# Convolution of two of four batches: seven taps on VectorE in place of banded products on TensorE

### What is the reference?

```python
def _attn_ref(x, weight):                 # x (4, 4224, 192), weight (8, 7)
    w = softmax(weight)                   # over the seven taps
    x_pad = np.concatenate([np.zeros((B, 6, D)), x], axis=1)
    x_unf = x_pad[:, idx, :].reshape(B, S, K, H, group)   # idx = s + k, 8 heads of 24 channels
    return np.einsum('hk,bskhg->bshg', w, x_unf).reshape(B, S, D)

def _moe_ref(x, U, V, w_ch1, w_ch2):      # U (4224, 32), V (32, 4224)
    h = xt @ U @ V                        # xt: x with tokens last
    u = x + h.transpose(0, 2, 1)
    return u + np.maximum(u @ w_ch1, 0.0) @ w_ch2          # 192 -> 768 -> 192

def _moe2_ref(x, w_ch1, w_ch2):
    mixed = np.real(np.fft.fft(np.fft.fft(x, axis=1), axis=2))
    u = x + mixed
    un = (u - mean) / np.sqrt(var + 1e-06)                 # over the channels
    return u + np.maximum(un @ w_ch1, 0.0) @ w_ch2
# result: _moe2_ref(_moe_ref(_attn_ref(x)))
```

### Which lines change?

For batches 2 and 3 the host lays the input out as token rows with six zero tokens ahead, and one DMA loads 39 consecutive tokens (33 and the six before them) into each partition. For each of the eight heads ScalarE makes the first tap, and VectorE six more as scalar_tensor_tensor over 128 x 792 elements, the last of which writes back into the rows. They stand at the ends of the slots that TAP_SLOTS names: batch 2 from block 4 to block 18, batch 3 from block 31 to block 40. One DMA stores the rows, ScalarE and GpSimd split them as before, and the low-rank sum uses U in the new order of tokens, with 33 tiles in place of 35. Batches 0 and 1 are as before.

```diff
+BANDED = 2
+WIDE = [(0, 9), (9, 8), (17, 8), (25, 8)]
+TAP_START = (4, 31)
+TAP_SLOTS = {n: (4, 4, 5, 5) if n % 2 == 0 else (1, 1, 4, 4, 5, 5) for n in range(4, 9)}
+TAP_SLOTS.update({9: (5,), 10: (4, 4, 5, 5), 11: (2, 3, 4, 5), 12: (2, 4, 5)})
+TAP_SLOTS.update({n: (4, 5) for n in range(13, 20)})
+TAP_SLOTS.update({n: (4, 4, 5, 5) if n % 2 else (1, 1, 4, 4, 5, 5) for n in range(33, 42)})
+TAP_SLOTS.update({31: (4, 5), 32: (1, 2, 3, 4, 5, 5), 33: (1, 2, 3, 4, 5, 5)})
...
+def token_rows(x):
+
+    return np.concatenate([np.zeros((x.shape[0], PAD, D), x.dtype), x], 1)
...
+        xq = sb("xq", [128, N2 + PAD, D], F32)
...
+        uq = sb("uq", [128, N2, 2 * R], F32R)
+        acc = sb("acc", [128, 2, N2, HD], F32)
+        tapq = sb("tapq", [128, H, K], F32)
...
-            if c == 2:
-                spots = [(n0, 1), (n0 + 9, 1), (n0 + 10, 1), (n1, 1), (n1 + 1, 1), (n1 + 1, 3), (n1 + 2, 3), (n1 + 3, 1)]
-                stores = [(n0 + 9, 3), (n1, 3), (n1 + 1, 5), (n1 + 3, 3)]
-                loads = [(n0 - NB + 7, 1), (n0 - NB + 9, 1), (n0 + 10, 1), (n1 + 1, 1)]
-                parts = [(n0 + 9, 5), (n1, 5), (n1 + 2, 1), (n1 + 3, 5)]
-                t_last[(n1 + 4, 3)] = c
-            else:
-                spots = [(n0 + k, 1) for k in range(1, 9)]
-                stores = [(n0 + k, 3) for k in (2, 4, 6, 8)]
-                loads = [(n0 - NB + 2, 5), (n0 - NB + 4, 1), (n0 + 3, 1), (n0 + 5, 1)]
-                parts = [(n0 + k, 5) for k in (2, 4, 6, 8)]
-                t_last[(n0 + 9, 1)] = c
+            if c >= BANDED:
+                first = n0 + 9 if c == 2 else n0 + 8
+                parts = [(n, 5) for n in ((first, n1, n1 + 2, n1 + 3) if c == 2 else range(first, first + NP))]
+                for p, (n, m) in enumerate(parts):
+                    for k, half in ((0, 0), (2, 2)):
+                        high_at[(n, m - 4 + half)] = low_at[(n, m - 3 + half)] = [(c, p, k), (c, p, k + 1)]
+                    t_part[(n, m)] = (c, p)
+                t_last[(n1 + 4, 3) if c == 2 else (n1 + 1, 2)] = c
+                continue
+            spots = [(n0 + k, 1) for k in range(1, 9)]
+            stores = [(n0 + k, 3) for k in (2, 4, 6, 8)]
+            loads = [None, None, (n0 + 3, 1), (n0 + 5, 1)]
+            parts = [(n0 + k, 5) for k in (2, 4, 6, 8)]
+            t_last[(n0 + 9, 1)] = c
             for k, (n, m) in enumerate(spots):
                 p, first = k // 2, k % 2 * 2
                 conv[(n, m)] = [(c, p, first), (c, p, first + 1)]
                 high_at[(n, m + 1)] = low_at[(n, m + 2)] = conv[(n, m)]
             for p in range(NP):
                 store_piece[stores[p]], t_part[parts[p]] = (c, p), (c, p)
-                if (c, p) not in ((1, 0), (1, 1)):
+                if p > 1:
...
+        tap_at, first_tap_at, rows_at, rows_out_at = {}, {}, {}, {}
+        for c, start in ((2, TAP_START[0]), (3, TAP_START[1])):
+            order = [(h, k) for h in range(H) for k in range(1, K)]
+            spots = []
+            n = start
+            while len(spots) < len(order):
+                spots += [(n, m) for m in TAP_SLOTS[n] for _ in range(1)]
+                n += 1
+            for tap, spot in zip(order, spots):
+                tap_at.setdefault(spot, []).append((c,) + tap)
+                if tap[1] == 3 and tap[0] < H - 1:
+                    first_tap_at.setdefault(spot, []).append((c, tap[0] + 1))
+            n, m = spots[0]
+            first_tap_at.setdefault((n, m - 1) if m else (n - 1, M6 - 1), []).append((c, 0))
+            n, m = spots[len(order) - 1]
+            rows_out_at[(n, m + 1) if m + 1 < M6 else (n + 1, 0)] = c
+        rows_at[(0, 4)] = 2
+        rows_at[(at[(1, 0, 3)], 5)] = 3
...
+            def load_rows(c):
+                if c == BANDED:
+                    x_stored(e, 0)
+                    full(e, ("t", 0, NP - 1))
+                    e.wait_ge(v_stored[1], 16)
+                else:
+                    x_stored(e, c - 1)
+                    e.wait_ge(pool_xl, pair_of(c, 0, 0) - FILLS)
+                src = bass.AP(x_tokens.tensor, (c - BANDED) * (S + PAD) * D, [[N2 * D, 128], [D, N2 + PAD], [1, D]])
+                e.dma_start(xq[:], src).then_inc(q_in, 16)
+
+            def store_rows_of(c):
+                e.wait_ge(dve_tap, taps_done(c, H - 1, K - 1))
+                dst = bass.AP(xc[c].tensor, 0, [[N2 * D, 128], [D, N2], [1, D]])
+                e.dma_start(dst, xq[:, PAD:PAD + N2]).then_inc(q_out, 16)
...
+                    if (n, m) in rows_out_at:
+                        store_rows_of(rows_out_at[(n, m)])
+                    if (n, m) in rows_at:
+                        load_rows(rows_at[(n, m)])
+                    if (n, m) == (1, 4):
+                        e.dma_start(tapq[:], bass.AP(taps.tensor, N1 - K, [[0, 128], [QW, H], [1, K]])).then_inc(tap_in, 16)
+                        e.wait_ge(u_h, len(U_PARTS))
+                        e.wait_ge(u_l, len(U_PARTS))
+                        e.dma_start(u_raw[:, 0:N2], U_tokens).then_inc(ld_uq, 16)
...
+                j0, w = PIECES[p] if c < BANDED else WIDE[p]
+                rows, factor = (CT, uhl) if c < BANDED else (N1, uq)
+                if c >= BANDED:
+                    e.wait_ge(uq_l, 1)
...
-                    mm = e.matmul(o[0:2 * R, 0:2 * D], uhl[0:CT, j0 + j, :], src[0:CT, j].rearrange("p a d -> p (a d)"),
+                    mm = e.matmul(o[0:2 * R, 0:2 * D], factor[0:rows, j0 + j, :], src[0:rows, j].rearrange("p a d -> p (a d)"),
...
+                    copy(wide_pair(xhl[:, :, 0], 0, p, k), wide_pair(xq, PAD + WIDE[p][0], p, k)).then_inc(act_xh, 1)
+                    return
...
+            def first_tap(c, h):
+                e.wait_ge(tap_in, 16)
+                e.wait_ge(q_in, (c - BANDED + 1) * 16)
+                wait(e, dve_tap, taps_done(c, h - 1, 0))
+                e.activation(acc[:, h % 2], head_of(xq, h), ACT.Copy, scale=tapq[:, h, K - 1:K]).then_inc(act_tap, 1)
+
+            def factor_high():
+                e.wait_ge(ld_uq, 16)
+                copy(uq[:, :, 0:R], u_raw[:, 0:N2]).then_inc(uq_h, 1)
...
+                    for head in first_tap_at.get((n, m), ()):
+                        first_tap(*head)
+                    if (n, m) == (3, 2):
+                        factor_high()
...
+            def next_tap(c, h, k):
+                if (h, k) == (0, 1):
+                    e.wait_ge(q_in, (c - BANDED + 1) * 16)
+                if k == 1:
+                    e.wait_ge(act_tap, (c - BANDED) * H + h + 1)
+                else:
+                    e.wait_ge(dve_tap, taps_done(c, h, k - 1))
+                to = acc[:, h % 2] if k < K - 1 else head_of(xq, h, PAD)
+                e.scalar_tensor_tensor(to, head_of(xq, h, k), tapq[:, h, K - 1 - k:K - k], acc[:, h % 2],
+                                       ALU.mult, ALU.add).then_inc(dve_tap, 1)
+
+            def factor_low():
+                e.wait_ge(uq_h, 1)
+                e.tensor_tensor(uq[:, :, R:2 * R], u_raw[:, 0:N2], uq[:, :, 0:R].bitcast(F32), ALU.subtract).then_inc(uq_l, 1)
...
+                    for tap in tap_at.get((n, m), ()):
+                        next_tap(*tap)
+                    if (n, m) == (3, 3):
+                        factor_low()
...
-                w, cols = PIECES[p][1], slice(k * 2 * HD, (k + 1) * 2 * HD)
+                w, cols = (PIECES if c < BANDED else WIDE)[p][1], slice(k * 2 * HD, (k + 1) * 2 * HD)
                 high, low = [xhl[:, 0:w, n, cols] for n in range(2)]
+                part = xin[p % 2][:, 0:w, cols] if c < BANDED else wide_pair(xq, PAD + WIDE[p][0], p, k)
                 e.wait_ge(act_xh, pair_of(c, p, k) - FILLS // 2 + 1)
-                e.tensor_tensor(low, xin[p % 2][:, 0:w, cols], high.bitcast(F32), ALU.subtract).then_inc(pool_xl, 1)
+                e.tensor_tensor(low, part, high.bitcast(F32), ALU.subtract).then_inc(pool_xl, 1)
```

More of the change, by code:

```diff
@@ L147, in wait, with program @@
     e.wait_ge(sem, value)
-def program(nc, x, weight, U, V, w1a, w2a, w1b, w2b, f1, wave, bc, mirror, backward_in, ident_in, out):
+def program(nc, x, weight, U, V, w1a, w2a, w1b, w2b, x_tokens, U_tokens, f1, wave, bc, mirror, backward_in, ident_in, out):
     B = out.shape[0]
@@ L174, in program @@
         z = sb("z", [HC, 2, KC, N2], F32)
-        sb("early_rest", [128, NT * D + (V_PARTS[1][1] - V_PARTS[1][0]) * 128 + PW * 2 * D - 2 * KC * N2], F32)
+        xq = sb("xq", [128, N2 + PAD, D], F32)
         xin = [sb(f"xin{n + 1}", [128, PW, D], F32) for n in range(2)]
@@ L419, in program @@
             "mix_added dve_bs dve_mv act_sd dve_r0 pool_rc pool_r").split()]
+        q_in, q_out, tap_in, act_tap, dve_tap, ld_uq, uq_h, uq_l = [
+            sem(n) for n in "q_in q_out tap_in act_tap dve_tap ld_uq uq_h uq_l".split()]
         pe_tb = [sem(f"pe_tb{n}") for n in range(2)]
@@ L472, in x_stored, with taps_done, head_of @@
         def x_stored(e, c):
+            if c >= BANDED:
+                e.wait_ge(q_out, (c - BANDED + 1) * 16)
```

(21 more changed lines are left out.)

### What did one profiled run look like?

How to read it: one execution, slowest core, us unless ns; L and a number is a source line. 1 busy time by engine, 2 the same in 40 slices (tenths; PEclk the granted TensorE clock), 3 DMA queues, 4 the chain that set the end, 5 groups by cost and what they waited for, 6 DMA issues and landing times.

```text
span 1185.5 us, 22144 instructions
## 1 busy us (share of the span) xinstructions
PE 1158.5 (98%) x7708; PEld 1135.6 (96%) x7708; DVE 735.0 (62%) x2058; ACT 625.4 (53%) x1687; POOL 425.1 (36%) x543
## 2 busy tenths in 40 slices
PE   6899999999999999999999999999999999999998
PEld 5799999999999999999999999999999999999998
DVE  4655565767664577555557676755556677766664
ACT  5455544444565665444445556543445565656554
POOL 0133342443354445323332454512123355432331
PEclk9899999999999999999999999999999999999999
DMA  8856442333445432234314232222222333232220
GB/s 288 270 175 205 157 134 77 102 114 104 146 154 185 140 99 85 77 109 128 123 58 136 91 123 91 73 81 75 81 75 94 93 95 109 93 99 75 91 71 31
DMA packets 85718, 136.45 MB, mean 115 GB/s; under 512 B 11208, under 2 KB 55444, under 8 KB 85595
## 3 DMA queue, kind: packets, MB, share of 16 engines
q1 hardware_dynamic: 77990, 116.04, 31.3%
q0 software_dynamic: 7616, 18.99, 5.0%
HBM read 79.73 MB, written 57.71 MB: 116 GB/s over the span
## 4 chain that ended last, share of the span: by engine, by line
PE 93%; DVE 3%; DMA 2%; SPq 1%; issue 1%; ACT 1%; DVEq 0%; ACTq 0%
PE bank L815 21%; PE bank L816 9%; PE bank L796 8%; PE bank L803 8%; PE bank L804 7%; PE bank L797 7%; PE bank L800 7%; PE bank L819 4%; PE bank L913 4%; PE bank L930 3%; PE bank L877 3%; PE bank L849 2%; PE bank L818 2%; PE bank L897 2%; PE bank L836 1%; PE bank L857 1%
## 5 line engine op out<-in xcount | busy, mean ns | idle before, releaser
L1191 DVE SCALAR_TENSOR_TENSOR ht<-bank,ht 128x384 fp32r<-128x384 f32 x528 | 293.9, 557 | 390.0 <-ACT ht L1003 385.1
L1003 ACT ACTIVATE ht<-bank 128x384 fp32r<-128x384 f32 x528 | 259.3, 491 | 493.5 <-PE bank L804 493.1
L815 PE MATMUL bank<-w,ht 128*128 128x384 f32 x1320 | 426.4, 372 | 0.5 <-DVE ub L1199 0.2
L816 PE MATMUL bank<-w,ht 128*128 128x192 f32 x1320 | 332.1, 252 | 0.0
L1445 POOL TENSOR_TENSOR ub<-ub,tmp 128x576 f32<-128x576 f32 x87 | 124.4, 1430 | 414.3 <-DVE ub L1199 278.0
L815 PEld LDWEIGHTS bank<-w,ht 128*128 128x128 f32 x1320 | 249.3, 189 | 3.4 <-issue 0.7
L816 PEld LDWEIGHTS bank<-w,ht 128*128 128x128 f32 x1320 | 252.3, 191 | 0.0
L796 PE MATMUL bank<-uth,w1h 128*128 128x384 f32 x528 | 189.9, 360 | 0.0
L800 PE MATMUL bank<-utl,w1h 128*128 128x384 f32 x528 | 178.5, 338 | 2.4 <-DVE utl L1216 2.4
L803 PE MATMUL bank<-uts,w1s 128*128 128x384 f32 x528 | 179.4, 340 | 1.2 <-DVE uts L1224 1.2
L797 PE MATMUL bank<-uth,w1l 128*128 128x384 f32 x528 | 179.4, 340 | 0.0
(11 more groups left out here) (116 smaller groups left out, 1738.6 us busy)
## 6 DMA issues: line engine op xcount, KB each, us to landing
ub<-x_two SPq DMA_DIRECT2D x44, 288.0 KB, 3.0
mix<-mixed SPq DMA_DIRECT2D x44, 288.0 KB, 3.3
out<-ub SPq DMA_DIRECT2D x43, 288.0 KB
xin<-in_x SPq DMA_DIRECT2D x12, 864.0 KB, 7.0
x_conv<-xin SPq DMA_DIRECT2D x12, 756.0 KB
f1t<-f_copy SPq DMA_DIRECT2D x44, 198.0 KB, 2.5
vch<-v_split SPq DMA_DIRECT2D x42, 192.0 KB, 2.7
mixed<-rowk SPq DMA_DIRECT2D x88, 74.2 KB
```

The source lines that it names most:

```text
L815: e.matmul(dn[t][:, 0:2 * D], hh, w2[ph][:, m, :], start=(m == 0), stop=False)
L816: mm = e.matmul(dn[t][:, 0:D], hl, w2[ph][:, m, 0:D], start=False, stop=False)
L1003: e.activation(hth[q % 4], up[q % 3][:, 0:TOK], ACT.Relu).then_inc(act_h, 1)
L1191: e.scalar_tensor_tensor(htl[q % 4], up[q % 3][:, 0:TOK], 0.0, hth[q % 4].bitcast(F32), ALU.max, ALU.subtract).then_inc(dve_l, 1)
```

### What were the times without the change?

| | before |
|---|---|
| median of three runs | 1188.36 us (1188.3 to 1189.82) |
| profiled execution | 1187.36 us, span 1185.5 us |
| TensorE busy | 1158.5 us (98%), granted clock 0.996 |
| VectorE busy | 735.0 us (62%) |
| ScalarE busy | 625.4 us (53%) |
| GpSimd busy | 425.1 us (36%) |
| DMA | 136.45 MB, mean 115 GB/s |
| chain that ended last | TensorE 93%, VectorE 3%, DMA 2% |

### What was predicted before the run?

TensorE, busy for 98% of the span, was taken as the bound; 31 us of new waits against 23 us saved made it 8 us slower, 1196 us, between 1174 and 1210.

### Did it help?

The kernel now needs 1.7% more time.

The changed kernel takes 1207.65 us, the median of four runs (1205.79 to 1211.22), against 1188.33 us before: ratio 1.017, with a 95% interval of 1.0155 to 1.0184. It is slower by 19 us.

The account below looks back on a forecast made before the run.

Parts of the forecast that it names:

- The saving on TensorE: Batches 2 and 3: 16 slots lose 1.30 us of banded products, about 20.5 us; with slow starts and low-rank products, 23 us.
- A tap: On VectorE, 792 elements at 1.04 ns each plus 0.15 us fixed: about 1.0 us, 93 us for all 96.
- The place: Most taps stand in a block's last two slots, ahead of the residual addition; two taps make the first residual 1.5 us late.
- The size of these delays: Block ends: fourteen blocks with two taps there lose 22 us, some nine with one tap 8 us.
- The start: The 3.8 MB load of token rows in the crowded start may cost 1 us.
- The strongest counter-case: If a tap takes 0.85 us and longer Fourier slots absorb half the delay: waits near 10 us, 1175 us; faster 0.32.

### Why the kernel became slower, and the prediction with it

The measured outcome has one main cause. VectorE works through its stream in order, and the change put most of its 96 taps, 1.04 us each, at the ends of the last two of a block's six slots, ahead of the residual addition that frees the PSUM banks for the next block's first down product. TensorE, which has no slack, waited for this addition 30.4 us in all (0.2 us before), and the slots that hold these waits became 36 us longer, against a saving of 22 us. With the same taps moved behind the residual addition these waits fell to 1.1 us and the kernel took 1181.74 us, where the changed kernel took 1207.65 and the kernel before 1188.33. With the taps cut to one element it took 1174.7 us. VectorE's busy share was 69% in the changed kernel and 71% in the one that is 26 us faster, so its share tells nothing of this.

**The saving on TensorE, forecast at 23 us: right.** All slots but those with the new waits and the start became 22.3 us shorter; a slot with four banded products went from 3.19 to 1.73 us. One part of the forecast was slightly off: twelve slots at 1.30 us and four with eight tiles in place of nine are 20.2 us, not 20.5.

**A tap, estimated at 1.0 us from additions of 192 and 384 elements: right**, at 1.037 us. The Trainium skill (VectorE: DVE Perf Modes, section The TRN2 errata) has (N + 151) / 0.96 ns for an fp32 tensor_tensor; as an estimate for the 792 elements of a tap this gives 0.98 us, and the trace shows 6% more. ScalarE's first tap took 0.95 us.

**The place, taps ahead of the residual addition, as the reason for a loss: right.** The boundary between two blocks was read with both engines side by side, and the forecast of 1.5 us for two taps came near the 1.75 us that the timeline then showed. The Trainium skill (Perfetto Trace Analysis, section Tensor Engine Instruction (MATMUL, LD_WEIGHTS)) calls VectorE a strict FIFO; the trace agrees, with the residual at 573.10 us, only as the second tap, begun at 572.14, ends.

**The size of these delays, forecast at 22 us for fourteen blocks with two taps and 8 us for nine with one: too small.** Here the step failed that mattered most. The fourteen blocks lost 26.4 us, 1.9 us each and not 1.6, and those with one tap, ten of them, 9.9 us. The forecast read one boundary, where the down product starts half a microsecond behind the end of the first residual addition, and gave the fourteen blocks this slack; only for the nine it allowed more, up to 1.5 us, where additions of the Fourier rows stand beside the tap. The runs show three other things in its place.

At a boundary of that form less of the gap can be used: at block 37 of the changed kernel the first residual addition, 0.35 us long, ends at 573.45 and the product starts at 573.59, 0.14 us later, so that of 0.50 us before only 0.36 was slack. With the 0.1 us by which the two taps of the slot before delay the lows, this makes the 1.75 us.

At blocks 9, 13 to 19 and 33 the kernel before had no slack at all. Its VectorE makes other additions ahead of the residual there, and the product already followed within 0.15 us of the end of the first residual addition, as at block 15:

```profile
247.80 0.25 DVE L1294 TENSOR_TENSOR rowm<-bank,qb 99x95 f32<-99x95 f32 x1
...
247.96 0.88 DVE L1199 TENSOR_TENSOR ub<-bank,ub 128x192 f32<-128x192 f32 x3
...
248.46 0.41 PE L815 MATMUL bank<-w,ht 128*128 128x384 f32 x1
```

There one tap in the last slot cost 1.0 to 1.3 us (blocks 13 to 19) and two cost 2.2 us (block 33) and 2.95 us (block 9).

And the taps of the slot before do push in some blocks: the lows behind them came 1.3 us late ahead of block 9 and 0.8 us late ahead of block 35, which lost 2.5 us. The forecast had said "more" for this case, but its sum had hardly anything for it. With the last slot's taps moved one slot earlier, so that up to four follow one another there, the kernel took 1210.4 us: they count in full as long as VectorE's stream does not run dry behind them.

The forecast's total for TensorE's new waits, 31 us with 1 us for the start, looks exact beside the 30.4 us that the waits show, but that is a comparison of unlike things: the recorded idle time begins at the modelled end of the product before, and a product that need not wait starts about 0.2 us ahead of that end. At block 37 the recorded wait is 1.58 us and the slot is 1.81 us longer; over 23 blocks this makes about 5 of the 5.8 us between 30.4 and 36.2.

**The start, forecast at 1 us: too small, and not only for the reason given.** In the changed kernel the part ahead of block 5 was 2.8 us longer; in the four variants of it 1.3 to 2.1 us; of this, the part ahead of block 0 was 1.9 us longer, and 0.6 to 1.1 us in the variants. About half a microsecond of it lies in block 3, where the second split of U was put. The profiled execution of the changed kernel also had a lower TensorE clock there, 0.55 on average from 33 to 44 us, where the kernel before and three of the variants had 0.69 and the fourth 0.53. The change has no new transfer or operation before 44 us, so what the changed kernel has there above its variants is not shown to be its doing.

**The store of the convolved rows: not in the forecast at all.** It is one transfer of 3.2 MB, and block 20, which needs tiles whose loads were issued behind it, has a slot 2.7 us longer. With the store issued later this went, and 3.7 us of wait turned up where the store then was.

Together: 6 us on the waits, 2 on the start, 3 on the store and 1 on the saving are the 11 to 12 us between the forecast of 1196 and 1207.65 us. The direction and the mechanism were right, the amount was less than half.

**The strongest counter-case (1175 us with waits near 10 us, if a tap takes 0.85 us and the longer slots with a Fourier product absorb half of the delay):** neither condition held. The taps took 1.04 us, and behind blocks with a Fourier product in the slot before the last (35 to 39) 1.8 us each were lost all the same.

### What carries over to other kernels?

Work moved to an engine with 38% of its time free is not free: ask for each piece what stands behind it in that engine's stream, and how early the bound engine needs that. Here the slack at the end of a block was 0.4 us where it was read and nothing in nine other blocks, and the same 96 operations cost 33 us with most of them in front of the addition that frees a bank and 7 us with the last slot's behind it. Read the slack at each kind of place and not at one. Count all that stands in front since the stream last ran dry, not only the last slot, and count a wait by the starts of the products around it: recorded idle time leaves out the lost overlap.

### What did the runs show of the hardware?

A wait of TensorE can cost more than its length, because the granted clock may fall with it. In the changed kernel's profile and in that of the kernel with the later store, TensorE waits the same 2.9 us at the start of block 9. These are 16 us of each that hold this wait and what follows (columns: busy times of TensorE, its weight loads, VectorE, ScalarE and GpSimd, then the granted clock, DMA share and GB/s), the changed kernel first:

```profile
177.00:193.00 16.00, 13.11 (x87) 12.71 (x86) 11.81 (x22) 5.75 (x15) 4.04 (x2) 1.00 0.21 63
```

```profile
177.00:193.00 16.00, 13.47 (x80) 13.46 (x81) 9.20 (x19) 5.12 (x13) 4.04 (x2) 0.89 0.20 63
```

In the second a part of the stretch is at half clock, 1.2 GHz in place of 2.4, and block 9 takes 16.82 us in place of 15.36: 1.5 us more for the same wait. The Trainium skill (TensorE: Matmul & The Clock Gate, section What's actually happening) has these two levels, set by how busy the engine has been; the traces agree in that each fall between the start and the last block came at the end of a wait or just behind it, and they also show that the same wait does not always bring one. This fits a part of the scatter: the four runs of the changed kernel, 1205.79, 1206.79, 1208.52 and 1211.22 us, have mean granted clocks of 0.993, 0.994, 0.991 and 0.989, while all runs of the kernel before, with few waits, lie within 3.5 us. It fits as well the 2 us by which the kernel with taps one slot earlier passed its range: its profiled execution, 1213.94 us at a mean clock of 0.987, has falls in blocks 9, 11, 20, 33 and 35 that the changed kernel's does not have, and these blocks are 1.4 to 2.5 us longer each, at nearly the same sum of waits (57 and 58 us); its other three runs had 0.990.
